# List stage of a chained mixture-of-experts kernel: order of the first tile's products and transposes

### What does this kernel compute?

```python
# attention with a decaying state, per batch and head
y[t] = r[t] @ (state + u * k[t] v[t]^T)
state = w * state + k[t] v[t]^T
# x: 3072 rows of 384; mixture of 8 experts, F = 1024
keep = x @ w_skip > 0
e = argmax(x @ w_gate);  p = softmax(x @ w_gate)[e]
x = x + p * (relu(x @ w1[e]) @ w2[e])   # kept rows; the others stay x
# dense layer, F = 2048
h = x @ w_in
out = (h * clip(h + 3, 0, 6) / 6) @ w_out
```

### What does the change do?

- TensorE: the first high x high products of tile 0 wait only for xgT_hi; the wait for xgT_lo stands ahead of the passes that read it (in both pieces). The second piece's transposes are taken between the two halves of w1's low pass. The transposes of tile 1's rows come one pass later, behind the second layer's high x high pass of piece 1.
- ScalarE: six of the eight w2 copies come ahead of the first rows' copy; the ReLU copies of each half are taken as their products end, and the second piece's rows are copied between them.
- VectorE: `route_rank` is cut in two, and the copies of the list's ids come ahead of the last group's ranks.

```diff
--- before.py
+++ after.py
@@ -747,21 +747,31 @@
 
                 eng.activation(w2_hi[:, f, :], raw2[:, f, :], ACT.Copy).then_inc(s_w2hi, 1)
 
-            rows_high(0, 0)
-            eng.wait_ge(s_raw2, 16 * W2_PARTS)
-            for f in range(G1 - 2):
-                w2_high(f)
-            rows_high(0, 1)
-            for f in range(G1 - 2, G1):
-                w2_high(f)
-            for t in range(TH):
-                for part in range(2):
-                    eng.wait_ge(s_h0, 2 * t + part + 1)
-                    eng.activation(h_rows[t][0:TW[t], part * FW:(part + 1) * FW], p_h0[t][part][0:TW[t], :], ACT.Relu).then_inc(s_hrows, 1)
+            def first_relu(t, part):
+
+                eng.wait_ge(s_h0, 2 * t + part + 1)
+                eng.activation(h_rows[t][0:TW[t], part * FW:(part + 1) * FW], p_h0[t][part][0:TW[t], :], ACT.Relu).then_inc(s_hrows, 1)
+
+            def hidden_high(t):
+
                 for part in range(2):
                     eng.wait_ge(s_h0T, 2 * t + part + 1)
                     eng.activation(hT_hi[:, part * FB:(part + 1) * FB, t * P:t * P + TW[t]],
                                    p_hT0[t][part][:, 0:FB * TW[t]].rearrange("p (f t) -> p f t", f=FB), ACT.Copy).then_inc(s_hhi0, 1)
+
+            eng.wait_ge(s_raw2, 16 * W2_PARTS)
+            for f in range(G1 - 2):
+                w2_high(f)
+            rows_high(0, 0)
+            for f in range(G1 - 2, G1):
+                w2_high(f)
+            first_relu(0, 0)
+            rows_high(0, 1)
+            first_relu(0, 1)
+            hidden_high(0)
+            for part in range(2):
+                first_relu(1, part)
+            hidden_high(1)
             n_tiles = tiles_planned(eng)
 
             def last_gain(t):
@@ -1065,9 +1075,9 @@
                                   xgT_hi[:, kc, :], xgT_lo[:, kc, :], kc == 0, kc == KC - 1)
                     a.then_inc(s_h, 1)
 
-            def first_half(t, x_part, w1_part):
-
-                for part in range(2):
+            def first_half(t, x_part, w1_part, parts=range(2)):
+
+                for part in parts:
                     for kc in range(KC):
                         if w1_part is w1_lo:
                             eng.wait_ge(s_w1lo, kc + 1)
@@ -1098,7 +1108,7 @@
             def second_layer(j, m, i):
                 of_first = isinstance(j, int) and j == 0
                 for t in range(TH):
-                    if t == TH - 1:
+                    if t == TH - 1 and not of_first:
                         with eng.If(n_tiles > j + 1):
                             rows_T(j + 1, m + i, 1 - i)
                     wait(eng, s_y2ev, TH * j + t + 1 - TH)
@@ -1106,6 +1116,9 @@
                         first_second(t, hT_hi, w2_hi)
                         if t == 0:
                             hidden_T(1)
+                        else:
+                            with eng.If(n_tiles > 1):
+                                rows_T(1, 0, 1)
                         first_second(t, hT_lo, w2_hi)
                         a = first_second(t, hT_hi, w2_lo)
                     for f in () if of_first else range(G1):
@@ -1129,16 +1142,19 @@
             half_T(0, 0, 0)
             go_on(ON[0], p_kT)
             eng.wait_ge(s_rows, NT)
+            eng.wait_ge(s_gThi, 1)
+            first_half(0, xgT_hi, w1_hi)
             eng.wait_ge(s_gTlo, 1)
-            first_half(0, xgT_hi, w1_hi)
             first_half(0, xgT_lo, w1_hi)
+            first_half(0, xgT_hi, w1_lo, range(1))
             half_T(0, 0, 1)
-            first_half(0, xgT_hi, w1_lo)
+            first_half(0, xgT_hi, w1_lo, range(1, 2))
             eng.wait_ge(s_who0, 2)
             eng.wait_ge(s_rt, routed(NC + 1, 1))
-            eng.wait_ge(s_gTlo, TH)
+            eng.wait_ge(s_gThi, TH)
             first_half(1, xgT_hi, w1_hi)
             hidden_T(0)
+            eng.wait_ge(s_gTlo, TH)
             first_half(1, xgT_lo, w1_hi)
             first_half(1, xgT_hi, w1_lo)
             n_tiles = tiles_planned(eng)
@@ -1371,6 +1387,8 @@
                     eng.wait_ge(s_place, group - (NC - 1) + 1)
                     for b in range(some.start, some.stop):
                         eng.tensor_scalar(in_place[b][:, :], token[:, P:TT], place[:, b:b + 1], None, ALU.is_equal).then_inc(s_in_place, 1)
+
+            def route_tile(rt, some):
                 rt(eng.tensor_scalar(tile_f[:, some], slot_f[:, some], 1.0 / TT, 0.5 / TT - 0.5, ALU.mult, ALU.add), free=True)
                 rt(eng.tensor_tensor(slot_f[:, some], slot_f[:, some], miss[:, some], ALU.add))
                 rt(eng.tensor_scalar(tile_f[:, some], tile_f[:, some], WHOLE, -WHOLE, ALU.add, ALU.add))
@@ -1404,6 +1422,7 @@
                 if b == 2:
                     route_total(rts[of], of, of, every)
                     route_rank(rts[of], of, of, every, p_count)
+                    route_tile(rts[of], every)
                     route_slot(rts[of], of, every)
                 if b == 2 and c == NC - 1:
                     eng.tensor_scalar(skip[:, :], p_count[:, B, 0:1], -1.0 / P, 1.0, ALU.mult, ALU.add).then_inc(s_skip, 1)
@@ -1417,6 +1436,7 @@
                 if b == 3 and c == NC - 1:
                     route_total(rts[c], c, c, half_A)
                     route_rank(rts[c], c, c, half_A, p_countA)
+                    route_tile(rts[c], half_A)
                     route_slot(rts[c], c, half_A)
                     eng.wait_ge(s_ktr, NT)
                     eng.wait_ge(s_c, NT)
@@ -1443,10 +1463,11 @@
             route_choice(rts[NC], p_logit2, half_B)
             route_sums(rts[NC])
             route_total(rts[NC], NC, last, half_B)
-            route_rank(rts[NC], NC, last, half_B, p_countB)
             eng.wait_ge(s_listed, 16)
             eng.tensor_copy(who[0][:, 0, :], listed[:, 0, :])
             eng.tensor_copy(listed_f[:, :], listed[:, 1, 0:1]).then_inc(s_listed_f, 1)
+            route_rank(rts[NC], NC, last, half_B, p_countB)
+            route_tile(rts[NC], half_B)
             eng.wait_ge(s_listed_f, 1)
             eng.wait_ge(s_own, 1)
             eng.tensor_tensor(who[0][:, 1, 0:1], p_own[:, 0:1], listed_f[:, :], ALU.add).then_inc(s_who0, 1)
```

### What did one profiled run look like?

The page is one execution under the profiler, slowest core; times in us unless marked ns, Lnnn a source line. Parts: engine busy times, 40 slices in busy tenths (PEclk is TensorE's granted clock), DMA queues, the critical chain, the costliest instruction groups (busy, mean ns, idle before and its releaser), DMA issues.

```text
span 703.7 us, 13808 instructions
## 1 busy us (share of the span) xinstructions
PE 693.6 (99%) x5132; PEld 629.5 (89%) x5132; DVE 373.8 (53%) x773; ACT 323.7 (46%) x704; POOL 140.1 (20%) x190
## 2 busy tenths in 40 slices
PE   7999999999999999999999999999999999999998
PEld 5888888879999999899999999999999989998997
DVE  5677667778777777565443333333333333334332
ACT  4777777645555555554443333333333333323222
POOL 8757876443222221100000000000000000000000
PEclk9999999999999999999999999999999999999999
DMA  7888777628666669200020002000200020001001
GB/s 136 194 198 200 183 169 173 202 62 295 210 222 210 212 212 299 93 2 0 1 90 0 1 1 90 0 1 1 90 1 1 0 90 1 1 0 46 1 0 46
DMA packets 106762, 65.71 MB, mean 93 GB/s; under 512 B 79764, under 2 KB 102296, under 8 KB 106704
## 3 DMA queue, kind: packets, MB, share of 16 engines
q1 hardware_dynamic: 102688, 60.13, 30.1%
q0 software_dynamic: 2560, 4.60, 2.1%
q10 hardware_dynamic: 1456, 0.20, 0.2%
HBM read 53.37 MB, written 12.48 MB: 94 GB/s over the span
## 4 chain that ended last, share of the span: by engine, by line
PE 93%; DVE 2%; DMA 2%; issue 1%; ACT 1%; POOL 1%; POOLq 0%; DVEq 0%; ACTq 0%
PE bank_A L1024 8%; PE bank_A L1025 8%; PE bank_A L1023 8%; PE bank_L L1023 4%; PE bank_L L1025 4%; PE bank_L L1024 4%; PE bank_P L1025 4%; PE bank_P L1024 4%; PE bank_P L1023 4%; PE bank_kT L1024 4%; PE bank_kT L1025 4%; PE bank_kT L1023 4%; PE bank_A L940 3%; PE bank_YT L965 3%; PE bank_YT L1025 3%; PE bank_YT L1024 3%
## 5 line engine op out<-in xcount | busy, mean ns | idle before, releaser
L1575 DVE TENSOR_TENSOR g_lo<-g,g_hi 128x512 fp32r<-128x512 f32 x96 | 66.5, 692 | 67.0 <-ACT g_hi L810 67.0
L810 ACT ACTIVATE g_hi<-g 128x512 fp32r<-128x512 f32 x96 | 60.7, 632 | 73.1 <-DVE g L1573 73.1
L1573 DVE SCALAR_TENSOR_TENSOR g<-cut,bank_A 128x512 f32<-128x512 f32 x60 | 41.2, 688 | 92.8 <-ACT cut L807 92.8
L807 ACT ACTIVATE cut<-bank_A 128x512 f32<-128x512 f32 x60 | 35.9, 598 | 101.3 <-PE bank_A L1025 100.8
L1025 PE MATMUL bank_A<-mT_hi,wi_lo 128*128 128x512 f32 x180 | 71.0, 394 | 0.0
L1024 PE MATMUL bank_A<-mT_lo,wi_hi 128*128 128x512 f32 x180 | 70.9, 394 | 0.0
L1023 PE MATMUL bank_A<-mT_hi,wi_hi 128*128 128x512 f32 x180 | 70.0, 389 | 0.0
L654 ACT ACTIVATE bank_A<-ident,own 128x128 f32<-128x128 f32 x188 | 58.2, 356 | 22.6 <-DVE A_sb L1284 21.6
L1573 DVE SCALAR_TENSOR_TENSOR g<-cut,bank_kT 128x512 f32<-128x512 f32 x36 | 24.7, 687 | 66.6 <-ACT cut L807 66.6
L807 ACT ACTIVATE cut<-bank_kT 128x512 f32<-128x512 f32 x36 | 21.5, 598 | 70.1 <-PE bank_kT L1025 70.1
L1023 PE MATMUL bank_kT<-mT_hi,wi_hi 128*128 128x512 f32 x108 | 42.1, 389 | 0.9 <-DVE mT_lo L1566 0.9
(11 more groups left out here) (332 smaller groups left out, 1831.1 us busy)
## 6 DMA issues: line engine op xcount, KB each, us to landing
raw<-in_moe_w_dram SPq DMA_DIRECT2D x24, 512.0 KB, 6.0
raw<-in_moe_w_dram SPq DMA_DIRECT2D x7, 1536.0 KB
r_in<-in_r_dram SPq DMA_DIRECT2D x24, 192.0 KB, 3.7
v_in<-in_v_dram SPq DMA_DIRECT2D x24, 192.0 KB, 3.5
x_scratch<-y_sb SPq DMA_DIRECT2D x24, 192.0 KB, 2.2
k_in<-in_k_dram SPq DMA_DIRECT2D x23, 192.0 KB, 4.0
m_in<-x_scratch SPq DMA_DIRECT2D x5, 768.0 KB, 5.1
out_dram<-o_sb SPq DMA_DIRECT2D x10, 384.0 KB, 3.2
```

The costliest lines, as they stand in the source:

```text
L807: eng.activation(cut[f % 2][:, :], p_H[f % 3][:, :], ACT.Relu, bias=0.5, scale=1.0 / 6.0).then_inc(s_cut, 1)
L810: eng.activation(g_hi[f % 4][:, :], g[f % 2][:, :], ACT.Copy).then_inc(s_ghi, 1)
L1573: eng.scalar_tensor_tensor(g[f % 2][:, :], cut[f % 2][:, :], 1.0, p_H[f % 3][:, :], ALU.min, ALU.mult).then_inc(s_g, 1)
L1575: eng.tensor_tensor(g_lo[f % 4][:, :], g[f % 2][:, :], g_hi[f % 4][:, :].bitcast(F32), ALU.subtract).then_inc(s_glo, 1)
```

### How long did it take before?

| | us |
|---|---|
| median of 3 runs | 705.25 |
| lowest, highest | 704.29, 705.47 |
| the profiled execution's own time | 705.49 |
| its span in the trace | 703.7 |
| PE busy | 693.6 (99%) |
| DVE busy | 373.8 (53%) |
| ACT busy | 323.7 (46%) |
| POOL busy | 140.1 (20%) |

### What was expected?

TensorE was taken to bound the kernel, almost unbroken from 147 to 170 us, with only 1.56 us of open waits. Savings of 0.70 + 0.10 + 0.51 = 1.3 us took 705.25 to 703.95 us, range 703.2 to 704.9.

### Faster or slower?

The edit hardly moved the run time (-0.17%).

Over 20 executions each, the kernel before takes 704.35 us (median; 703.96 to 705.85) and the changed kernel 703.18 us (702.82 to 704.97): 1.17 us less, ratio 0.9983, 95% interval 0.9976 to 0.9990. That is a small real gain, of 0.17%. The profiled execution took 703.04 us, its span 701.3 us; PE is busy for 691.5 us (99%), DVE 373.8, ACT 323.7, POOL 140.6.

The account below looks back on a forecast made before the run.

Parts of the forecast that it names:

- the one held likeliest: Whole kernel: a time within 0.2% of before, chance 0.55, against 0.38 faster and 0.07 slower.
- The first wait: TensorE's 0.70 us wait for xgT_lo of tile 0, claimed to fall to about nothing.
- The second wait: TensorE's 0.35 us wait for tile 0's second gathered rows, claimed to stay, with three more products done before it.
- The index copies: VectorE's index copies come earlier, which may bring tile 1's gather and the plan forward by 0.1 us.
- The third wait: TensorE's 0.51 us wait for tile 1's gather, claimed to go, its transposes moving behind a pass of 1.62 us.
- The terms add up: Savings ahead of the dense layer simply sum and reach the end: 0.70 + 0.10 + 0.51 = 1.3 us.
- The three terms: The summed savings: 0.70 us for xgT_lo, 0.10 us from earlier index copies, 0.51 us for tile 1's gather.
- The feared collision: Next w2 load starts earlier into tile 1's open gather, delaying it four or five us; near 708 us, slower chance 0.07.

### Why the prediction came near the gain and missed the time

The times below are medians. "The dip" is a stretch of 3 to 4 us near 138 us, ahead of the change, in which TensorE's granted clock is half in some executions (mean clock of the execution 0.998 or less); "at equal clock" means executions without it (mean clock 1.00). "The gather" is that of tile 0's rows, at 142.7 to 143.3 us, from which positions in different traces are counted. "The front part" is all of the change ahead of tile 0's second layer. Experiments with parts of the change were compared with the changed kernel across two groups of runs, between which the kernel before differs by 0.25 us at equal clock (703.88 and 704.13 us).

**The step that failed is the base.** The forecast took 1.30 us off 705.25 us, the median of three executions. Twenty executions gave 704.35 us. Two of the three first times (705.25 and 705.47) lie where the executions with the dip lie: those have medians of 705.3 to 705.6 us, the others 703.9 to 704.1 us. The change measured 1.17 us against the 1.30 us forecast; off the right base the forecast would have been 703.05 us, for a measured 703.18 us. The range of 703.2 to 704.9 us missed by 0.02 us for this reason. The outcome itself, a gain of under 0.2%, is the one held likeliest. That the gain came so near is in part luck, as the steps below show.

**The main cause of the 1.17 us is tile 1's wait for its gathered rows.** At equal clock TensorE lost 0.84 us there in the kernel before: 0.68 us ahead of the transposes and 0.16 us from the first group of them to the products behind the second. With the transposes one pass later this is gone. That move alone started tile 1 0.77 us earlier in the trace (24.49 us after the gather, against 25.26). At equal clock it took 0.42 us off the median (703.88 to 703.46 us); six executions do not fix its size closer. With the move undone and all the rest of the change kept, the kernel took 704.32 us against 704.22 us for before (ratio 0.9999, 0.9991 to 1.0008): nothing was left. The rest of the gain, 0.35 to 0.45 us by the traces (1.12 to 1.22 us in all, less 0.77), comes from the front part, and counts only with the move.

Step by step:

- *"The first wait, 0.70 us, falls to nothing": right in kind, mis-sized.* At equal clock the wait for the low parts (xgT_lo) is 0.39 us by the idle figure and 0.59 us by starts (eight transposes start at 146.43 and the product behind them at 147.86 us, against 146.84 and 147.68 us after). With the dip VectorE was still busy with the routing and the wait was longer. Putting the wait back into the changed kernel raised the median at equal clock from 703.1 to 703.7 us. With it back, the kernel was no faster than the kernel before with the transposes moved alone (703.73 against 703.46 us), though it had every other part of the change. So this wait is the part of the front that shows a gain. That ScalarE had time for six w2 copies ahead of the rows held: they ran from 142.24 us for 2.58 us, and it then waited 1.95 us.
- *"The second wait, 0.35 us for the second gathered rows, stays": it was hardly there.* At a clock of 1.00 these rows were in time in the kernel before, without any wait (products at 150.03, transposes at 150.73 us). With the dip the changed order met them in time too: with only the wait for xgT_lo put back, products start at 151.63 and the transposes at 152.33 us, again 0.70 us apart. By starts the new order waits 0.00 to 0.09 us for them in the two traces after. Behind them it made a small wait of its own. The second piece's products start 1.04 us behind the start of the group before them in one trace after and 0.90 us in the other, against 0.78 us in the kernel before. ScalarE now makes a ReLU copy ahead of the copy of the second rows, which these products need. So 0.12 to 0.26 us is given back. The forecast counted ScalarE's order for the first rows and not for the second. The timeline of ACT in the changed kernel's second trace:

```profile
151.43 0.60 ACT L753 ACTIVATE h_rows<-bank_YT 128x512 f32<-128x512 f32 x1 [3.07 <-PE bank_YT L1084]
151.92 0.40 ACT L736 ACTIVATE xgT_hi<-bank_kT 128x288 fp32r<-128x288 f32 x1
```

- *"The index copies bring the next gathers 0.1 us forward": no sign of it.* From the gather of tile 0's rows to that of tile 1's, GpSimd took 13.82 us before (142.90 to 156.72), and 14.00 us (142.87 to 156.87) and 13.87 us in the two traces after.

```profile
142.90 1.06 POOL L553 DMA_INDIRECT xg<-x_scratch,listed  x1 [3.56 <-DMA listed<-slot_scratch]
...
156.72 1.18 POOL L553 DMA_INDIRECT xg<-x_scratch,who  x1 [0.91 <-POOL who L582]
```

```profile
142.87 1.06 POOL L553 DMA_INDIRECT xg<-x_scratch,listed  x1 [3.69 <-DMA listed<-slot_scratch]
...
156.87 1.20 POOL L553 DMA_INDIRECT xg<-x_scratch,who  x1 [0.91 <-POOL who L582]
```

- *"The third wait, for tile 1's gather, goes, 0.51 us": right in kind, too small, and not a term by itself.* The figure in brackets counts from the modelled end of the last product, which overlaps the next start, and misses the gap between the two groups of transposes. By starts the wait was 0.84 us. The Trainium skill ("Perfetto Trace Analysis", "Tensor Engine Instruction (MATMUL, LD_WEIGHTS)") says that TensorE's end times are estimated from the instruction's size and a delay of SBUF, a model and not a measurement. The rows here fit that: groups of three products in an unbroken run start every 0.70 us and are shown 0.86 us long.
- *"The terms add up": they do not.* Tile 1's gather hangs on GpSimd and VectorE, not on TensorE. Whatever TensorE gained ahead of it was waited away as long as the transposes stood where they were: 1.08 us of idle time there with the front part changed, 0.52 us without. The three terms gave about the right sum because one was too large, one too small, and the given-back part was missing.
- *The feared collision* of the next w2 load with tile 1's gather did not show. The load went out 17.09 us after the gather of tile 0's rows, against 17.37 us in the kernel before without the dip, and TensorE met tile 1's rows at 163.62 us without a wait. With the transposes moved back these rows came 0.27 us later than before, not the feared four or five; whether the load has a part in that is not shown.

**What a dip of the clock changes.** In executions with the dip the change took 1.65 us off (705.63 to 703.98 us), without it 1.0 us (704.13 to 703.12 us), in runs taken together. By the trace of the kernel before with the dip, TensorE waited 0.90 us by starts for the low parts (146.95 to 148.69 us, where 0.84 us was work) and 0.51 us for the second rows (150.86 to 152.07 us, where 0.70 us was work), which without the dip came in time. So there the front part should carry more. That split was read from one trace and not run apart.

```profile
146.95 1.04 PE L1008 MATMUL bank_kT<-ident 128*128 128x128 f32 x8
...
150.86 0.86 PE L1074 MATMUL bank_X<-w_hi,xgT_lo 128*128 128x512 f32 x3
```

### What carries over to other kernels?

A wait on something that another chain sets, here a gather that hangs on a plan, absorbs everything gained ahead of it. Move the consumer behind independent work first; only then do savings in front count. Read what a TensorE wait costs from the starts of the neighbouring instructions, not from the idle figure. And before a forecast of 1 us, look at the granted clock ahead of the stage and at how the few times of before scatter, since one dip, 1.4 to 1.5 us of the kernel before, was worth more than the whole change (1.17 us).

### What did the runs show of the hardware?

TensorE's granted clock fell to half for 3 to 4 us near 138 us in some executions and not in others. In the trace of the kernel before with the dip and in the first trace of the changed kernel, which has none, the same instructions stand ahead of it, and the engine was busy for 1.33 of the 2.00 us up to 136 us and for 2.00 of the 2.00 us from there to 138 us. 11 of 35, 6 of 23 and 6 of 12 executions of the kernel before, and 12 of 32 of the changed one, have a mean clock of 0.998 or less. What decides it is not shown. The Trainium skill ("TensorE: Matmul & The Clock Gate", "What's actually happening") says of this gate that it takes two values only, half clock and full clock. The trace of the kernel before agrees: by single us (busy us and instructions of PE, PEld, DVE, ACT, POOL, then granted clock, DMA share, GB/s) the low stretch shows a clock of 0.57, 0.50, 0.50 and 0.72, that is 0.50 with the two ends inside a slice:

```profile
138.00:139.00 1.00, 1.00 (x16) 0.67 (x10) 0.90 (x7) 0.89 (x1) 0.78 (x1) 0.57 0.41 144
139.00:140.00 1.00, 1.00 (x12) 0.99 (x12) 0.75 (x5) 0.00 (x0) 0.20 (x1) 0.50 0.02 1
140.00:141.00 1.00, 1.00 (x11) 0.64 (x8) 0.89 (x1) 0.02 (x1) 0.00 (x0) 0.50 0.00 0
141.00:142.00 1.00, 1.00 (x8) 1.00 (x8) 0.34 (x1) 0.64 (x2) 0.00 (x0) 0.72 0.07 2
```

The same dip costs the two kernels different amounts. It brought TensorE 1.5 us late to the last logits; it cost the kernel before 1.4 to 1.5 us (705.31 against 703.88 us, 705.63 against 704.13 us) and the changed one 0.9 us (704.02 against 703.09 us, 703.98 against 703.12 us). Without the dip the changed kernel waits for tile 0's gather (0.87 and 0.74 us), a wait that lateness can use up, but so does the kernel before (0.72 us). There the dip made new waits behind it, for the low parts and the second rows. That this is the reason for the difference is read from the traces and not run apart.
